# One unit's attention output made token-major: which operand moves, where the halves land, and where the slot sums go

**Profiler page.** One profiled execution on the slowest core, in us unless ns is written; L12 is line 12 of the kernel. 1 busy time (PEld: TensorE's weight loads), 2 busy tenths in 40 slices (PEclk: granted clock), 3 DMA queues, 4 the chain that ended last, 5 costly groups with the idle time before them and its releaser, 6 DMA issues.

```text
span 386.2 us, 13007 instructions
## 1 busy us (share of the span) xinstructions
PE 370.3 (96%) x5264; PEld 332.7 (86%) x5264; DVE 237.8 (62%) x425; ACT 203.9 (53%) x378; POOL 62.3 (16%) x83
## 2 busy tenths in 40 slices
PE   6889899999999999899999999999999999999996
PEld 5778788888887234699999999999999999999996
DVE  7455667677775803787575557665656575566662
ACT  5444666665542324766555556555655555565552
POOL 7632565665400200000000000000000000000000
PEclk9599999999999999999999999999999999999999
DMA  8406999999946999100020002000200020002002
GB/s 257 155 4 211 410 409 407 410 407 409 342 172 240 371 423 381 57 2 0 0 84 0 3 0 81 0 0 0 81 0 0 0 81 0 0 2 81 0 2 81
DMA packets 18677, 53.73 MB, mean 139 GB/s; under 512 B 2944, under 2 KB 11136, under 8 KB 18272
## 3 DMA queue, kind: packets, MB, share of 16 engines
q1 hardware_dynamic: 18256, 53.45, 36.3%
q10 hardware_dynamic: 400, 0.00, 0.1%
HBM read 48.73 MB, written 4.72 MB: 138 GB/s over the span
## 4 chain that ended last, share of the span: by engine, by line
PE 86%; DVE 2%; issue 1%; ACT 1%; DVEq 0%; ACTq 0%
PE out_ps L1208 52%; PE h_ps L1191 6%; PE score_ps L946 5%; PE inc_ps L956 3%; PE wide L1129 3%; PE wide L1153 3%; PE y_ps L978 2%; PE turn_ps L938 2%; PE y_ps L973 2%; PE x_ps L964 2%; PE inc_ps L1003 1%; PE inc_ps L1010 1%; PE wide L1174 1%; DVE acc L788 1%; PE wide L1115 1%
## 5 line engine op out<-in xcount | busy, mean ns | idle before, releaser
L1208 PE MATMUL out_ps<-w_hi,act_hi 128*128 128x384 f32 x384 | 128.7, 335 | 1.1 <-DVE act_lo L918 1.1
L1208 PE MATMUL out_ps<-w_lo,act_hi 128*128 128x384 f32 x384 | 129.1, 336 | 0.0
L1208 PE MATMUL out_ps<-w_hi,act_lo 128*128 128x384 f32 x384 | 128.3, 334 | 0.0
L913 DVE TENSOR_TENSOR act<-relu_h 128x512 f32<-128x512 f32 x96 | 66.4, 691 | 73.3 <-ACT relu_h L668 73.3
L668 ACT ACTIVATE relu_h<-h_ps 128x512 f32<-128x512 f32 x96 | 57.5, 599 | 90.1 <-PE h_ps L1191 90.1
L1208 PEld LDWEIGHTS out_ps<-w_lo,act_hi 128*128 128x128 f32 x384 | 72.0, 188 | 3.9
L1208 PEld LDWEIGHTS out_ps<-w_hi,act_hi 128*128 128x128 f32 x384 | 72.1, 188 | 1.4 <-ACT act_hi L671 1.4
L1208 PEld LDWEIGHTS out_ps<-w_hi,act_lo 128*128 128x128 f32 x384 | 72.1, 188 | 0.0
L918 DVE TENSOR_TENSOR act_lo<-act,act_hi 128x512 fp32r<-128x512 f32 x96 | 66.4, 692 | 5.0 <-ACT act_hi L671 1.0
L671 ACT ACTIVATE act_hi<-relu_h 128x512 fp32r<-128x512 f32 x96 | 60.8, 633 | 3.8
L1191 PE MATMUL h_ps<-mix_t,gin 128*128 (+1 forms) x96 | 37.4, 391 | 0.3 <-DVE gin L896 0.3
(11 more groups left out here) (162 smaller groups left out, 420.9 us busy)
## 6 DMA issues: line engine op xcount, KB each, us to landing
w_sb<-in_w SPq DMA_DIRECT2D x16, 768.0 KB, 9.4
rk<-in_rk_t SPq DMA_DIRECT2D x22, 512.0 KB, 6.8
w_room<-in_w SPq DMA_DIRECT2D x8, 768.0 KB, 7.8
vals<-in_rkv_n SPq DMA_DIRECT2D x24, 192.0 KB, 5.8
out_dram<-y_sb SPq DMA_DIRECT2D x5, 768.0 KB, 3.5
w_early<-in_w SPq DMA_DIRECT2D x4, 768.0 KB, 6.5
w_w<-in_w SPq DMA_DIRECT2D x4, 768.0 KB, 7.3
w_in_sb<-in_w_in SPq DMA_DIRECT2D x3, 1024.0 KB, 13.4
```

Source lines behind the costliest of these rows:

```text
L913: nc.vector.tensor_tensor(act[f % 2][:, :], relu_h[f % 2][:, :], relu_h[f % 2][:, :], ALU.mult).then_inc(act_done, 1)
L1208: last = nc.tensor.matmul(out_ps[t][:, 0:DM], a[f % 4][:, tok], w[:, f], start=(f == 0 and i == 0), stop=(f == NF - 1 and i == 2))
```

**Timings so far.**

| what | value |
|---|---|
| median of 3 executions | 387.74 us (386.08 to 389.27) |
| profiled execution | 387.92 us, span 386.2 us |
| busy over the span | TensorE 96%, VectorE 62%, ScalarE 53%, GpSimd 16% |
| TensorE busy, 60 to 80 us | 19.02 of 20 us, granted clock 1.00 |
| DMA, 60 to 80 us | share 1.03, 409 GB/s |
| DMA, 100 to 120 us | share 0.56, 207 GB/s |
| granted clock, 10 to 25 us | 0.66 |
| GpSimd keys, waits for the load of rk | 29.8 us in 17 waits |

**Computes.**

```python
# 1. linear attention with a decaying state, per batch and head
cur   = outer(u * k[t], v[t])
y[t]  = r[t] @ (state + cur)
state = w[:, None] * state + outer(k[t], v[t])
# 2. soft mixture: x is y as (3072 tokens, 384)
logits = x @ phi                       # 3072 x 32 slots
d = softmax(logits, axis=0)            # over tokens
slot_in = d.T @ x                      # 32 x 384
slot_out[e] = relu(slot_in[e] @ w1[e]) @ w2[e]     # 8 experts, 4 slots each
x = softmax(logits, axis=1) @ slot_out
# 3. dense layer
out = relu(x @ w_in) ** 2 @ w_out      # 384 -> 2048 -> 384
```

**Change tried.** The outputs of a unit become token-major: the scores and the queries are now the stationary operand, the values and the state the moving one, so y_ps holds 64 tokens by 48 channels. The batches of even number go to one bank and those of odd number to the other, and the two halves of an odd batch's tokens are swapped in the partitions, so that four products fall on four different quarters of the array. They stay swapped through the rest of the kernel; the store puts them back, in three transfers per group in place of one. ScalarE copies y_ps in one instruction into x_sb (the first two pairs of heads into `staged`, moved over once per chunk), TensorE transposes that, and VectorE (ScalarE for one unit in four) copies the turned tile into x_t, with 96 rows in place of 112. The gather goes in one part of 385 columns into turn_ps, the bank of the turned keys, in the fourth unit of a chunk; logits and weights each move one unit later. The swap table, the second phi table, three of the four phi loads and the clearing of y_ps and inc_ps go. After the last unit the logits now wait for a transpose and one more copy.

```diff
+STORES = 3
 XC = DM + 1
-XHALF = 193
+STAGED = 4 * D
...
+                store(out[g], slice(0, P), slice(0, P), slice(0, B, 2))
+                for j in range(2):
+                    store(out[g], SUBS[1 - j], SUBS[j], slice(1, B, 2))
...
-            chained(nc.gpsimd.memset(swap[:, :], 0.0))
-            for rows, cols in ((slice(0, D), slice(SECOND, PAIR)), (slice(SECOND, PAIR), slice(0, D)),
-                               (slice(SECOND // 2, SECOND), slice(D, SECOND))):
-                own = slice(rows.start, rows.stop) if rows.start != SECOND // 2 else cols
-                chained(nc.gpsimd.tensor_copy(swap[rows, cols], ident[rows, own]))
...
-            def copy_ya(n, hp):
+            def copy_y(n, hp, odd):
+
+                into = staged[:, :, 2 * D * hp:2 * D * (hp + 1)] if hp < 2 else x_sb[:, :, 2 * D * hp:2 * D * (hp + 1)]
+                into = into.rearrange("p (a o) e -> p o a e", o=2)
+                part = y_ps[:, :].rearrange("p (o w) -> p o w", o=2)[:, :, 0:SPARE].rearrange("p o (a e) -> p o a e", e=2 * D)
                 sc.wait_ge(y_mm, n + 1)
-                nc.scalar.activation(x_t[0:PAIR, hp, :, 0:SUB],
-                                     y_ps[0:PAIR, 0:B * SUB].rearrange("p (b t) -> p b t", t=SUB),
-                                     ACT.Copy).then_inc(ya_done, 1)
+                nc.scalar.activation(into[:, 0:1 + odd], part[:, 0:1 + odd], ACT.Copy).then_inc(y_done, 1)
...
-            def copy_x(n, hp):
+                                     ACT.Copy).then_inc(kt_done, 2 if isinstance(c, int) and n == UNITS - 1 else 1)
+
+            def turned_x(n, hp):
                 sc.wait_ge(x_mm, n + 2)
-                nc.scalar.activation(
-                    x_sb[:, :, 2 * D * hp:2 * D * (hp + 1)].rearrange("p b (h e) -> p b h e", e=D),
-                    x_ps[:, :].rearrange("p (b h e) -> p b h e", h=2, e=SECOND)[:, :, :, 0:D],
-                    ACT.Copy).then_inc(x_done, 1)
+                nc.scalar.activation(x_t[0:2 * D, hp], x_ps[0:2 * D, :].rearrange("p (b t) -> p b t", t=P), ACT.Copy
+                                     ).then_inc(xt_done, 1)
+
+            def move_staged(c):
+
+                sc.wait_ge(gather_mm, c + 2)
+                nc.scalar.activation(x_sb[:, :, 0:STAGED], staged[:, :, :], ACT.Copy).then_inc(moved, 1)
...
-            clear(y_ps[:, :], 2 * BANK).then_inc(ps_cleared, 1)
-            clear(inc_ps[:, :], 2 * BANK).then_inc(ps_cleared, 1)
...
-            def copy_yb(n, hp):
-                ve.wait_ge(y_mm, n + 1)
-                nc.vector.tensor_copy(x_t[0:PAIR, hp, :, SUB:P],
-                                      y_ps[0:PAIR, BANK:BANK + B * SUB].rearrange("p (b t) -> p b t", t=SUB)
-                                      ).then_inc(yb_done, 1)
+            def turned_x(n, hp):
+                ve.wait_ge(x_mm, n + 2)
+                nc.vector.tensor_copy(x_t[0:2 * D, hp], x_ps[0:2 * D, :].rearrange("p (b t) -> p b t", t=P)
+                                      ).then_inc(xt_done, 1)
...
-            def gathered(c, parts):
+            def gathered(c, sums):
 
                 ve.wait_ge(alpha_done, c + 1)
-                for half, (cols, part) in enumerate(zip((slice(0, XHALF), slice(XHALF, XC)), parts)):
-                    ve.wait_ge(gather_mm, 2 * c + 3 + half)
-                    last = nc.vector.scalar_tensor_tensor(acc[:, cols], acc[:, cols], ALPHA, part, ALU.mult, ALU.add)
-                last.then_inc(acc_done, HP)
+                ve.wait_ge(gather_mm, c + 2)
+                nc.vector.scalar_tensor_tensor(acc[:, :], acc[:, :], ALPHA, sums, ALU.mult, ALU.add).then_inc(acc_done, HP)
...
+            def x_of(hp, b):
+                if hp < 2:
+                    return staged[:, b, 2 * D * hp:2 * D * (hp + 1)]
+                return x_sb[:, b, 2 * D * hp:2 * D * (hp + 1)]
+
             def turn_x(hp):
                 for b in range(B):
-                    last = nc.tensor.transpose(x_ps[:, P * b:P * b + PAIR], x_t[0:PAIR, hp, b],
-                                               swap[0:PAIR, :] if b % 2 else ident[0:PAIR, 0:PAIR])
+                    last = nc.tensor.transpose(x_ps[0:2 * D, P * b:P * (b + 1)], x_of(hp, b), ident[:, :])
                 last.then_inc(x_mm, 1)
 
-            def into_y(j, x, b):
-                return y_ps[head_rows(x), BANK * j + SUB * b:BANK * j + SUB * (b + 1)]
-
-            def within(hp, j, b, x):
-                h = x ^ (b % 2)
-                nc.tensor.matmul(into_y(j, x, b), vals[hp][SUBS[j], b, D * h:D * (h + 1)], scores[hp % 2][SUBS[j], h, b],
-                                 start=(b == 0), stop=False, skip_group_check=True)
+            def into_y(j, h, b):
+
+
+                at = BANK * (b % 2) + 2 * D * (b // 2) + D * h
+                return y_ps[SUBS[j ^ (b % 2)], at:at + D]
+
+            def within(hp, j, b, h):
+                nc.tensor.matmul(into_y(j, h, b), scores[hp % 2][SUBS[j], h, b], vals[hp][SUBS[j], b, D * h:D * (h + 1)],
+                                 start=(b < 2 and h == 0), stop=False, skip_group_check=True)
 
             def from_state(hp, j, b, h):
                 state = state_b[KEY_ROWS[h], b] if j else state_a[KEY_ROWS[h], hp, b]
-                return nc.tensor.matmul(into_y(j, h ^ (b % 2), b), state, queries[KEY_ROWS[h], hp // 2, hp % 2, b, j],
+                return nc.tensor.matmul(into_y(j, h, b), queries[KEY_ROWS[h], hp // 2, hp % 2, b, j], state,
                                         start=False, stop=False, skip_group_check=True)
 
+            def output_within(hp):
+                for pair in range(0, B, 2):
+                    for h in range(2):
+                        for b in range(pair, pair + 2):
+                            for j in range(2):
+                                within(hp, j, b, h)
+
             def output_front(hp):
 
 
-                for b in range(B):
-                    for x in range(2):
-                        within(hp, 1, b, x)
-                        within(hp, 0, b, x)
-                for b in range(B):
-                    from_state(hp, 0, b, 0)
-                    last = from_state(hp, 1, b, 1)
+                for pair in range(0, B, 2):
+                    for h in range(2):
+                        for b in range(pair, pair + 2):
+                            last = from_state(hp, h, b, h)
                 last.then_inc(y_front, 1)
 
             def output_back(hp):
 
-                for b in range(B):
-                    from_state(hp, 0, b, 1)
-                    last = from_state(hp, 1, b, 0)
+                for pair in range(0, B, 2):
+                    for h in range(2):
+                        for b in range(pair, pair + 2):
+                            last = from_state(hp, 1 - h, b, h)
                 last.then_inc(y_mm, 1)
 
             def slot_logits(hps):
                 for hp in hps:
                     for b in range(B):
-                        last = nc.tensor.matmul(spare_a[SLOTS * b:SLOTS * (b + 1), 0:P], phi_sb[b % 2][0:PAIR, hp],
-                                                x_t[0:PAIR, hp, b], start=(hp == 0), stop=(hp == HP - 1))
+                        last = nc.tensor.matmul(spare_a[SLOTS * b:SLOTS * (b + 1), 0:P], phi_sb[0:2 * D, hp],
+                                                x_t[0:2 * D, hp, b], start=(hp == 0), stop=(hp == HP - 1))
                 return last
 
-            def gather(parts):
-                for cols, part in zip((slice(0, XHALF), slice(XHALF, XC)), parts):
-                    for b in range(B):
-                        last = nc.tensor.matmul(part[SLOTS * b:SLOTS * (b + 1)], disp[:, SLOTS * b:SLOTS * (b + 1)],
-                                                x_sb[:, b, cols], start=True, stop=True)
-                    last.then_inc(gather_mm, 1)
+            def gather(sums):
+                for b in range(B):
+                    last = nc.tensor.matmul(sums[SLOTS * b:SLOTS * (b + 1)], disp[:, SLOTS * b:SLOTS * (b + 1)],
+                                            x_sb[:, b], start=True, stop=True)
+                last.then_inc(gather_mm, 1)
 
             def chunk(w, chunk_values):
 
@@ -1018,13 +1026,15 @@
                     pe.wait_ge(const_step, IDENT)
                     pe.wait_ge(end_done, w + hp)
                     pe.wait_ge(vals_in[hp], chunk_values)
-                    if hp == 1:
+                    if hp == 2:
                         pe.wait_ge(lg_done, w)
-                    elif hp == 2:
-                        pe.wait_ge(acc_done, w)
                     elif hp == 3:
+                        pe.wait_ge(disp_done, w)
                         pe.wait_ge(logits_done, w)
                     unit_state(hp)
...
+                    if hp == 3:
+                        pe.wait_ge(kt_done, w + hp)
+                        gather(turn_ps[:, 0:XC])
 
                     pe.wait_ge(const_step, IDENT)
                     pe.wait_ge(q2_done, w + hp)
@@ -1032,45 +1042,49 @@
```

(92 more changed lines are left out.)

65 lines of the change are left out of this document (28 added, 37 removed).

**Outcome.** The kernel now needs 1.6% more time.

The changed kernel took 394.5 us (median of 4 executions, 392.76 to 394.96) beside 388.18 us for the kernel before: a ratio of 1.0161, 95% interval 1.0107 to 1.0215. Measured again on another chip, beside most of the experiments, it took 395.13 us against 386.46 us, a ratio of 1.0231 (1.0189 to 1.0274). It is slower by 1.6% and 2.3%, 6 to 9 us.

A forecast was written before the change was run, and what follows sets the result against it. TensorE was taken to bound the attention where the change acts, the DMA queue close behind. Terms: -2.9 + 1.3 - 1.5 - 0.5 + 1.0 + 0.2 = -2.4 us, from 387.7 to 385.3 us, range 381.5 to 389.0.

The forecast's parts named there:

- The chain of the last logits: At the attention's end, the last logits stand behind one more transpose and one more copy: 1.0 us lost, all exposed.
- The last store: At the kernel's end, the two stores of the last odd tile cost perhaps 0.2 us.
- The gain of the products: In each attention unit, 32 products move 48 columns against 64-column weights: 0.12 us less per unit, 2.9 us over 24.
- The transposes: In each unit, four output transposes move 128 columns in place of 112: 0.06 us more per unit, 1.3 us in all.
- the end of the wait for the accumulator: In the attention, the gather's move to another bank stops the increments' waiting, 1.7 us in five waits: 1.5 us counted.
- less work at the start: At the kernel's start, less clearing and fewer tables may give 0.5 us.
- The strongest way to the other side: In every unit, y_ps without second buffer, its longer copy late: 0.2 us each, 4.8 us, about 390 us; no own chance.

**Why the prediction was wrong.**

A gain of 2.4 us was forecast, to 385.3 us; measured were 394.5 us against 388.2 us, slower by 6.3 us.

**The main cause was not in the forecast at all: TensorE's clock.** Once the attention is over the changed kernel makes its last logits by a longer way (copy, transpose, copy, logits), and TensorE is idle 1.79 us in four pieces. Its granted clock then falls from 1.00 to 0.50 (2.4 to 1.2 GHz) for 7 to 10 us, and the stretch from the peak's transpose to the experts' second layer takes 20.6 us in place of 16.6 us. In the profile of a second measurement of the same kernel (395.1 us) it takes 18.5 us. With seven filling products put into the idle pieces and nothing else changed, that stretch took 16.6 us, the clock stayed at 1.00, and the kernel took 391.4 us; on the same chip a kernel that kept the idle time (only a clearing of VectorE's had been moved) took 394.8 us. With about 2 us of idle time put into the kernel before at the same place, the clock fell there as well and the time rose from 387.5 to 391.9 us. So 1.9 to 4.0 us of the loss, by execution, are idle time's effect on the clock, on top of the idle time itself. The Trainium skill, "TensorE: Matmul & The Clock Gate", section "What's actually happening", says that the throttled state is the default and activity lifts it; both runs agree with that. The forecast has no term for the clock.

**The chain of the last logits was priced too low.** Forecast: 1.0 us. Measured: 1.84 us from the logits to the peak's transpose became 3.46 us, 1.6 us more; from the last state product, which takes in a 0.40 us wait ahead of the logits, 1.99 us became 4.08 us, 2.1 us more. The transposes, two copies and their signals were counted, but not that VectorE first clears the experts' banks (0.91 us), nor that the transposes stand behind 0.8 us of logits in TensorE's order. Taking away the clearing alone gave back 0.37 us of it; with the transposes also put ahead of the earlier logits the way from the last state product took 3.41 us, still 1.4 us more than before.

**The last store was priced far too low.** Forecast: 0.2 us. Measured: from the last product to the end of the span 3.3 us became 4.8 us. A tile in two half-height transfers has two issues of about 0.55 us in place of one of 0.36 us, and the six issues of the last group run one behind the other on one queue. With one transfer per tile the end took 3.3 us again. One queue is not all of it: with the second halves of both odd tiles issued from ScalarE's queue the end still took 4.2 us.

**The gain of the products is nothing.** Forecast: 0.12 us per unit, 2.9 us in all, since the increments with 48 moving columns take 0.39 us and the products of scores and values with 64 take 0.45 us. That took the increments for the new shape, and they are not: the forecast gave them 64 weight columns, but they have 64 and 48 by turns (`64*64` and `64*48` in their rows). The new output products all have 64 weight columns, and the 16 of scores and values take 0.46 us, as before. With half the moving columns they took 0.44 us; with 48 weight columns, 0.40 us. The old products, with 48 weight columns and 64 moving ones, took 0.46 us. The swap of the operands put the longer side into the weights and gained nothing. That the turns of 64 and 48 weight columns are what makes the increments short fits these numbers in direction only: they are as short (0.38 to 0.41 us) as products with 48 weight columns throughout, and why is open. The Trainium skill, "TensorE: Matmul & The Clock Gate", section "LDWEIGHTS (loading the stationary operand)", has the load's time go by the columns of the weights; the load records here agree (134 ns with 64 columns, 120 ns with 48). The Trainium skill, "TensorEngine Tiling (Array Packing)", section "Instruction Overhead", says that a product with few moving columns takes as long as one with 60; with 24 and 48 columns here the 16 products agree within 0.02 us.

**The transposes were right; the wait was worth more than forecast, and part of it was paid back.** Forecast for the transposes: 0.06 us per unit; measured: 0.48 us became 0.53 us. Forecast for the end of the wait for the accumulator: 1.5 us in all, 0.3 us a chunk; measured: the stretch ahead of those increments fell from 0.77 to 0.27 us, 0.5 us a chunk, and another of the same kind, a unit later, by 0.2 us. Against this 0.7 us stand 0.2 us for the transposes and 0.16 us for the increments ahead of the gather (0.57 for 0.41 us). All terms together made a steady chunk 0.43 us shorter (16.60 to 16.17 us), 1.3 us over three chunks. With the gather alone moved in the kernel before, a chunk gained only 0.13 us, so the new order of the copies has its part too.

**The second chunk ate what the later ones gained.** It grew from 17.87 to 18.37 us, and to 19.57 us in the second profile; over nine profiles of the changed kernel and its variants with w1 in its place it took 18.2 to 19.9 us. The rows of rk land every 3.7 us there, behind w1 in one queue, and the gather now falls into the fourth unit, behind ScalarE's wait for them. With w1 loaded after the attention the changed kernel's second chunk took 16.17 us. The 0.5 us forecast for less work at the start did not appear. The first increments began 0.5 us later, but that goes with the half rate early in both profiles (10.2 us of it, from 10.0 us on before and from 9.0 us on after): in the profiles without it they began at 11.1 us in either form of the kernel.

**The strongest way to the other side was named wrongly.** It was to be a late copy of y_ps in every unit, 4.8 us. That wait occurs once, 0.71 us in the second chunk. The larger part of the outcome came from the attention's end, and not from its units.

Together: clock 4.0, chain 1.6, stores 1.5, start 0.5, second chunk 0.5 and sixth 0.3 us, less 1.3 us in the steady chunks, give 7.1 us, the 7.0 us between the profiled spans of 386.2 and 393.2 us. Clock and chain, the attention's end, are 5.6 us of it. That is one pair of executions. In the second profile the clock cost 1.9 us and the second chunk 1.7 us, the chain 1.8 and the stores 1.5 us, with a span of 392.9 us; the attention's end is still the largest part, but with 3.7 of 6.7 us. With fills, a shorter chain, part of the stores on another queue and w1 loaded one chunk later the changed kernel took 387.25 us beside 387.61 us: level, with some 2.3 us of chain and stores still lost and 2.9 us gained in its second to fifth chunks. With w1 moved alone the kernel before took 386.62 us.

**What to carry to other kernels.**

Where a change lengthens a chain across engines at a seam between two stages, add up TensorE's idle time there and look at the granted clock behind it: 1.8 us of idle time cost another 1.9 to 4.0 us, and a few filling products gave them back. Before swapping the operands of small products, read their price from a stage whose weight columns and moving columns both match. Count the issues of the last stores, one by one, as part of the end.

**What the runs showed of the hardware.**

TensorE shows as busy through the whole half-rate stretch, 4.00 of 4.00 us in two windows at a clock of 0.50, so only the clock column gives it away. In the kernel before, idle time made on purpose (TensorE busy 2.03 of 4.00 us) was followed by the same fall. The same idle time does not cost the same each time: over seven profiles of the changed kernel and its variants that kept 1.6 to 1.8 us of it, the stretch behind it took 18.5 to 21.1 us, beside 16.6 us at full clock.

At the start of a kernel the stretch at half rate differs from execution to execution. In the profile of the kernel before it lasts 10.2 us and the first chunk takes 22.5 us; in the profile of the same kernel with w1 one chunk later there is none, and the first chunk takes 19.9 us. The kernel before took 384.8 to 385.2 us where its mean granted clock was 1.00 and mostly 387.3 to 388.8 us where it was 0.987. That is as large as many of the effects looked for here.

An issue of a 64-partition store of 96 KB takes SyncE's queue longer (about 0.55 us) than one of 128 partitions and 192 KB (0.36 us).
